# Attention kernel: q's low part and the denominators' sums moved from VectorE to GpSimd, the factor -1/16 split between q and k, two heads finished together

## The chip, the cores and the metric

The kernel runs on one core of a Trainium2 chip. The metric is the device time of one launch in microseconds. The engines are named as the profile names them: PE (TensorE), DVE (VectorE), ACT (ScalarE), POOL (GpSimd) and SP (SyncE, which here only issues DMAs).

## What is computed

The reference is attention with pooled queries, followed by a gated layer and a mixture of experts. The change touches attention only:

```python
# q, k, v: (2, 8, 1152, 64); 16 heads in all, 576 pooled queries each
q_pool = q.reshape(B, H, S // factor, factor, D).mean(axis=3)      # factor 2
scores = scale * np.matmul(q_pool, k.transpose(0, 1, 3, 2))        # scale 1/8
scores = scores - np.max(scores, axis=-1, keepdims=True)
attn = np.exp(scores)
attn = attn / (np.sum(attn, axis=-1, keepdims=True) + 1e-09)
return np.matmul(attn, v)
# then: gate = sigmoid(x @ w_gate); x = (gate * (x @ w_val)) @ w_out
# then: router with 8 normalisations, 8 experts of relu(x @ w1[e]) @ w2[e]
```

## The kernel before

**Precision.** Products run as fp32r (float32r) matmuls on split operands: each operand is written as a "hi" part, made by ACT as a plain copy, and a "lo" part, the rest, made by a subtraction. For scores, 64 channels fill only half of the 128 partitions, so k's tile `k_st` holds k_lo in rows 0 to 63 and k_hi in rows 64 to 127, q's tiles `q_hi` and `q_lo` hold q twice, and one product does two terms.

**Heads and tiles.** The 16 heads go in 8 pairs. A pair is 9 tiles of 128 queries (i = 0 to 8; tile 4, `COMMON`, holds 64 queries of each head, so its scores cost twice). For each tile PE makes scores against 1152 keys in three pieces, DVE takes their minimum (the scores are negative by the factor -1/16) in `part_min` and `nmax`, ACT exponentiates into `probs` with the row sums in `sums`, PE transposes `probs`, ACT and DVE write the transposed tile as `pT_hi` and `pT_lo`, and PE multiplies these with `v_st` for an older head (9 products a tile, 6 in tiles 4 to 6). The order on PE is written out: scores of tile g, transposes of tile g - 1, then the products with v.

**What else a pair needs.** For each head SP loads q, k (each twice, once for each half of the partitions) and v. POOL sums q's two rows (`q_sum`), makes k's low part (`split_k`), both parts of v (`split_v`) and, once a head's output is there, finishes it (`finish_head`): it adds the two halves of the output, multiplies by the reciprocals of the denominators and splits the product into x_hi and x_lo, four operations on 64 partitions. One half of the output has to change partitions first: SP copies it with a DMA into `o_other` (`shift`). The reciprocals go from `rcol` to DRAM with one DMA of 640 single elements (`store_recip`) and back, spread over 64 partitions, with another (`load_recip`, into `r_rows`), which waits for `r_stored`. `v_raw` is one buffer: `load_v` waits until POOL has split the head before (`v_split`). DVE makes `q_lo` (once in tile 1 and once in tile 6), and sums and inverts the denominators in tiles 0 and 5 (`reciprocals`).

All DMAs of SP go in program order through one queue; a wait ahead of one holds all those after it. The same holds for the instructions of POOL.

Of the kernel before, what the change touches and what calls it, by code (L numbers as in the profile page):

```python
# [21 lines left out]
PARTS = 128  # L22
# [10 lines left out]
QT = 5  # L33
# [17 lines left out]
WARM_UP, WARM_TILE = 26, 9  # L51
# [34 lines left out]
def build(nc, q, k, v, w_gate, w_val, w_out, w_router, w1, w2, out):  # L86
    with ExitStack() as ctx:
# [43 lines left out]
        with ExitStack() as s:  # L131
            def pair(name, shape, dt):
# [16 lines left out]
            o_other, r_rows, part_min, nmax, sums, den, rcol = allocate(s, [  # L149
# [6 lines left out]
                ("rcol", [PARTS, 2, QT], F32)])  # L156
# [80 lines left out]
        eps_set = sem("eps_set")  # L237
        const_step = sem("const_step")
# [11 lines left out]
        k_lo_done = [sem(f"k_lo_done{a}") for a in ("_first", "")]  # L250
        k_hi_done = sem("k_hi_done")
        q_hi_done = sem("q_hi_done")
        q_lo_done = sem("q_lo_done")
# [134 lines left out]

        def k_of(h, piece):
            k0, k1 = KPIECES[piece]  # L390
            return k_st[h % KRING][:, k0:k1], k_raw[h % 2][:, k0:k1]

        def q_cols(a):
            return slice(DIM * a, DIM * a + QLEN)

# [113 lines left out]
        def _(sp):  # L509
# [100 lines left out]
            sp.wait_ge(x_done, LAST)  # L610
# [49 lines left out]
        def _(pool):  # L660
# [5 lines left out]
            for a, pad in enumerate((slice(QLEN, QT * PARTS), slice(0, DIM))):  # L666
                for dst in (q_hi, q_lo):
                    nc.gpsimd.memset(f32(dst[a][:, pad]), 0.0).then_inc(const_done, 1)
            pool.wait_ge(const_done, 6)

            def sum_q(h):
                a = h % 2
                pool.wait_ge(q_loaded[a], 32 * (h // 2) + 32)
                if h >= 2:
                    pool.wait_ge(q_lo_done, h - 1)
                nc.gpsimd.tensor_tensor(q_sum[a][:], q_raw[a][:, 0], q_raw[a][:, 1], ALU.add).then_inc(q_summed[1], 1)

# [20 lines left out]
            def finish_head(h):  # L698
                a = h % 2
                own = o_all[h % ORING][rows_of(a), :]  # L700
                x_own = (rows_of(a), slice(h // 2 * QLEN, (h // 2 + 1) * QLEN))
                pool.wait_ge(o_shifted[a], 16 * (h // 2) + 16)
                nc.gpsimd.tensor_tensor(own, own, o_other[rows_of(a), :], ALU.add).then_inc(x_sum_done, 1)
                pool.wait_ge(x_sum_done, h + 1)
                pool.wait_ge(r_loaded[a], 16 * (h // 2) + 16)

                nc.gpsimd.tensor_tensor(x_hi[x_own], own, r_rows[rows_of(a), :], ALU.mult).then_inc(x_hi_done, 1)
                nc.gpsimd.tensor_tensor(own, own, r_rows[rows_of(a), :], ALU.mult).then_inc(x_scaled, 1)
                pool.wait_ge(x_hi_done, h + 1)
                pool.wait_ge(x_scaled, h + 1)  # L710
                nc.gpsimd.tensor_tensor(x_lo[x_own], own, f32(x_hi[x_own]), ALU.subtract).then_inc(x_done, 1)
# [14 lines left out]
            def pair_of_heads(p):  # L726
                h = 2 * p
                split_k(h + 1)
                split_v(h, 0)
                if p >= 1:  # L730
                    finish_head(h - 2)
                if h < LAST:
                    sum_q(h + 2)
                else:

                    pool.wait_ge(q_lo_done, NHEAD)
                    gv_chunk0()
                split_v(h + 1, 1)
                if p >= 1:

                    pool.wait_ge(v_split, h + 2)
                    finish_head(h - 1)
                    pool.wait_ge(x_done, h)
                if h < LAST:
                    split_k(h + 2)
                    sum_q(h + 3)

# [87 lines left out]
        def _(pe):  # L835
# [46 lines left out]
            def tile(g, pair, i):  # L882
                h = 2 * pair + (i >= COMMON)
                if i in (0, COMMON):
                    if g == 0:
                        pe.wait_ge(q_begin_lo_done, 1)
                    else:
                        pe.wait_ge(q_lo_done, h + 1)
                    pe.wait_ge(*k_there(h, 1))
                if g == Q_BEGIN // PARTS:  # L890
                    pe.wait_ge(q_lo_done, 1)
# [28 lines left out]

            pe.wait_ge(const_done, 6)


            warm(2, WARM_UP)
# [43 lines left out]
            def f1_first():  # L968
                pe.wait_ge(x_done, HEADS)
                for n, (f, blk) in enumerate(FIRST_F1):  # L970
                    if blk == 0:
                        pe.wait_ge(gv_split, f + 1)
                    if n == 2:
                        pe.wait_ge(x_done, LAST)
# [180 lines left out]
        def _(act):  # L1155
# [10 lines left out]
            def q_scaled(h, cols):  # L1166
                at = slice(q_cols(h % 2).start + cols.start, q_cols(h % 2).start + cols.stop)
                return nc.scalar.activation(q_hi[h % 2][:, at], q_sum[h % 2][:, cols], ACT.Copy, scale=-SCALE)

            def k_hi_part(h, piece):  # L1170
# [4 lines left out]
                copy(*k_of(h, piece)).then_inc(k_hi_done, 1)  # L1175
# [11 lines left out]
            def o_out(h, a, u):  # L1187
                cols = slice(u * QHALF, (u + 1) * QHALF)
                act.wait_ge(av_done, 2 * h + u + 1)
                if u == 0 and h >= ORING:  # L1190

                    act.wait_ge(x_done, (LAST + 1 if h >= LAST else h) - ORING + 1)
# [56 lines left out]
            for piece, done in enumerate((k_begin_loaded, k_loaded[0])):  # L1249
                k0, k1 = KPIECES[piece]  # L1250
                for half in range(2):
                    act.dma_start(k_raw[0][rows_of(half), k0:k1], k_dram[0][:, k0:k1]).then_inc(done, 16)
            act.wait_ge(q_begin_summed, 1)
# [184 lines left out]
        def _(dve):  # L1438
# [3 lines left out]
            def q_lo_part(h):  # L1442
                dve.wait_ge(q_hi_done, h + 1)
                q_part(h, slice(0 if h else Q_BEGIN, QLEN)).then_inc(q_lo_done, 1)

            def q_part(h, cols):
                a = h % 2
                at = slice(q_cols(a).start + cols.start, q_cols(a).start + cols.stop)
                return nc.vector.scalar_tensor_tensor(q_lo[a][:, at], q_sum[a][:, cols], -SCALE, f32(q_hi[a][:, at]),
                                                      ALU.mult, ALU.subtract)  # L1450
# [33 lines left out]

            def reciprocals(h, a):

                nc.vector.tensor_reduce(den[:, a], sums[:, COMMON * a:COMMON * a + QT], AX.X, ALU.add).then_inc(den_step, 1)
                dve.wait_ge(den_step, h + 1)
                if at_least(h, 2):
# [3 lines left out]
            def tile(g, pair, i):  # L1493
# [9 lines left out]
                if g == 1:  # L1503
                    q_lo_part(0)
                if i in (1, 6) and h < NHEAD - 1:
                    q_lo_part(h + 1)
# [5 lines left out]
                if i in (0, COMMON + 1) and h >= 1:  # L1512
                    reciprocals(h - 1, (h - 1) % 2)
# [3 lines left out]

            nc.vector.memset(sums[:, :, 2], EPS).then_inc(eps_set, 1)
# [6 lines left out]
            q_part(0, first).then_inc(q_begin_lo_done, 1)  # L1525
# [235 lines left out]
```

## Time and profile before

| | us |
|---|---|
| median of 3 runs (1264.41 to 1266.78) | 1266.24 |
| the profiled execution's own time | 1266.56 |
| its span in the trace (first to last instruction) | 1264.8 |
| attention's tiles, about | 9 to 271 |
| mean granted clock of TensorE | 0.999 |

The time outside the span is 1266.56 - 1264.8 = 1.76 us. Times in the trace are counted from the start of the span. The busy share of an engine counts its instructions; a matmul's end is modelled and lies over the start of the next one, so for PE the starts of successive tiles tell more than its busy time.

### The profile page before, as it was taken

The numbers are of one execution on the slowest core, as the hardware profiler recorded it, in microseconds if no ns is written. First come the engines' busy times: TensorE is split into PE (matmuls) and PEld (weight loads), VectorE is DVE, ScalarE is ACT, GpSimd is POOL, SyncE is SP. The second block draws the span as 40 slices with busy tenths as digits, with TensorE's granted clock in tenths as the row PEclk, the third lists the DMA queues.
The fourth block names the chain that finished last, engine by engine and source line by source line (L and its number), as shares of the span: only waits on it lengthen the run. The fifth ranks groups of instructions, "written<-read, shape, count | busy, mean of one in ns | idle before, by whom it ended". The sixth has DMA issues, their size and how long they took to land.

```text
span 1264.8 us, 19756 instructions
## 1 busy us (share of the span) xinstructions
PE 1247.0 (99%) x7538; PEld 1138.6 (90%) x7538; DVE 764.1 (60%) x1643; ACT 584.5 (46%) x1233; POOL 589.6 (47%) x449
## 2 busy tenths in 40 slices
PE   8999999999999999999999999999999999999998
PEld 7888888799999989999999999999999999999997
DVE  6998999982223232877575475466466466466443
ACT  6988988862323234543344233234234233233221
POOL 4678778841212247655245246246245245255221
PEclk9999999999999999999999999999999999999999
DMA  6887887212110232122122122122122122122112
GB/s 169 113 110 116 112 106 113 55 52 69 37 46 17 84 100 78 49 84 67 51 84 67 51 84 67 51 83 68 51 84 72 46 83 84 38 83 81 51 34 92
DMA packets 97752, 94.25 MB, mean 75 GB/s; under 512 B 14336, under 2 KB 72192, under 8 KB 97664
## 3 DMA queue, kind: packets, MB, share of 16 engines
q1 hardware_dynamic: 97344, 92.48, 31.3%
q8 instruction: 56, 0.92, 0.3%
q10 hardware_dynamic: 320, 0.59, 0.2%
q14 instruction: 32, 0.26, 0.1%
HBM read 88.59 MB, written 2.40 MB: 72 GB/s over the span
## 4 chain that ended last, share of the span: by engine, by line
PE 86%; DVE 9%; ACT 2%; DMA 1%; POOL 1%; issue 0%; SPq 0%; POOLq 0%; DVEq 0%
PE bank L986 11%; PE bank L988 11%; PE bank L987 11%; PE bank L1140 10%; PE bank L1141 10%; PE bank L1142 10%; DVE part_min L1498 4%; PE bank L963 4%; PE bank L964 4%; PE bank L965 4%; DVE pT_lo L1440 3%; PE bank L877 2%; PE bank L864 2%; PE bank L839 2%; PE bank L878 2%; ACT probs L1230 1%
## 5 line engine op out<-in xcount | busy, mean ns | idle before, releaser
L1617 DVE TENSOR_TENSOR c<-bank,c 128x256 f32<-128x256 f32 (+1 forms) x448 | 197.3, 457 | 280.6 <-PE bank L988 274.0
L797 POOL TENSOR_TENSOR w_lo<-w_raw,w_hi 128x512 fp32r<-128x512 f32 x128 | 163.6, 1299 | 287.7 <-ACT w_hi L1157 287.7
L1141 PE MATMUL bank<-w_lo,h_hi 128*128 128x512 f32 x576 | 224.8, 390 | 0.0
L1140 PE MATMUL bank<-w_hi,h_hi 128*128 128x512 f32 x576 | 224.8, 390 | 0.0
L1142 PE MATMUL bank<-w_hi,h_lo 128*128 128x512 f32 x576 | 224.1, 389 | 0.0
L1348 ACT ACTIVATE h_hi<-c 128x256 fp32r<-128x256 f32 (+1 forms) x256 | 112.5, 445 | 160.5 <-DVE c L1617 160.2
L1142 PEld LDWEIGHTS bank<-w_hi,h_lo 128*128 128x128 f32 x576 | 108.2, 188 | 23.0
L1140 PEld LDWEIGHTS bank<-w_hi,h_hi 128*128 128x128 f32 x576 | 108.2, 188 | 20.8
L1141 PEld LDWEIGHTS bank<-w_lo,h_hi 128*128 128x128 f32 x576 | 108.3, 188 | 20.0
L1157 ACT ACTIVATE c<-bank 128x256 f32<-128x256 f32 (+1 forms) x64 | 26.2, 410 | 214.2 <-PE bank L988 214.2
L1498 DVE TENSOR_REDUCE part_min<-bank 128x1 f32<-128x256 f32 (+2 forms) x216 | 112.7, 554 | 16.2 <-PE bank L878 13.2
L783 POOL TENSOR_TENSOR w_lo<-w_raw,w_hi 128x512 fp32r<-128x512 f32 x64 | 75.9, 1204 | 85.3 <-ACT w_hi L1157 85.3
L1608 DVE SCALAR_TENSOR_TENSOR h_lo<-c,h_hi 128x256 fp32r<-128x256 f32 (+1 forms) x256 | 114.4, 488 | 0.0
L987 PE MATMUL bank<-x_lo,w_hi 128*128 128x256 f32 (+1 forms) x384 | 113.7, 296 | 0.0
L986 PE MATMUL bank<-x_hi,w_hi 128*128 128x256 f32 (+1 forms) x384 | 113.4, 295 | 0.0
L988 PE MATMUL bank<-x_hi,w_lo 128*128 128x256 f32 (+1 forms) x384 | 113.3, 295 | 0.0
L1157 ACT ACTIVATE pT_hi<-bank 128x256 fp32r<-128x256 f32 (+2 forms) x216 | 102.2, 496 | 22.8 <-PE bank L839 21.6
L783 POOL TENSOR_TENSOR w_lo<-w_sum,w_hi 128x512 fp32r<-128x512 f32 x64 | 82.2, 1305 | 61.2 <-ACT w_hi L1157 61.2
L1230 ACT ACTIVATE probs<-bank,nmax 128x640 f32<-128x640 f32 (+1 forms) x144 | 105.4, 744 | 9.1 <-DVE nmax L1500 9.0
L1440 DVE TENSOR_TENSOR pT_lo<-bank,pT_hi 128x256 fp32r<-128x256 f32 (+2 forms) x216 | 108.6, 545 | 0.2
L1157 ACT ACTIVATE w_hi<-w_raw 128x1024 fp32r<-128x1024 f32 (+2 forms) x128 | 96.9, 781 | 4.6 <-PE bank L988 3.0
L877 PE MATMUL bank<-k_st,q_hi 128*128 128x256 f32 (+2 forms) x240 | 88.5, 383 | 10.0 <-ACT probs L1230 3.9
(146 smaller groups left out, 3033.2 us busy)
## 6 DMA issues: line engine op xcount, KB each, us to landing
w_raw<-in_moe_w SPq DMA_DIRECT2D x64, 512.0 KB, 3.5
w_raw<-in_moe_w SPq DMA_DIRECT2D x64, 256.0 KB, 3.1
q_raw<-in_q SPq DMA_DIRECT2D x30, 288.0 KB
k_raw<-in_k SPq DMA_DIRECT2D x30, 288.0 KB, 7.7
wo_raw<-in_moe_w_out SPq DMA_DIRECT2D x16, 384.0 KB, 3.4
v_raw<-in_v SPq DMA_DIRECT2D x16, 288.0 KB, 5.9
gv_raw<-in_moe_w_gate SPq DMA_DIRECT2D x12, 256.0 KB, 2.9
gv_raw<-in_moe_w_val SPq DMA_DIRECT2D x12, 256.0 KB, 3.2
```

Source lines behind the costliest of these rows:

```text
L783: return nc.gpsimd.tensor_tensor(w1_lo[m][:, to], src, f32(w1_hi[m][:, to]), ALU.subtract)
L797: ins = nc.gpsimd.tensor_tensor(w2_lo[:, u % 2, c], w2_raw[:, c], f32(w2_hi[:, u % 2, c]), ALU.subtract)
L986: nc.tensor.matmul(dst, wh, xh, start=start, stop=False)
L987: nc.tensor.matmul(dst, wh, xl, start=False, stop=False)
L988: return nc.tensor.matmul(dst, wl, xh, start=False, stop=stop)
L1140: nc.tensor.matmul(bank[:, 3 + i], hh, wh, start=first, stop=False)
L1141: nc.tensor.matmul(bank[:, 3 + i], hh, wl, start=False, stop=False)
L1142: mm = nc.tensor.matmul(bank[:, 3 + i], hl, wh, start=False, stop=last)
L1157: return nc.scalar.activation(dst, src, ACT.Copy)
L1440: return nc.vector.tensor_tensor(dst, src, f32(hi), ALU.subtract).then_inc(done, 1)
L1498: nc.vector.tensor_reduce(part_min[:, t, j:j + 1], scores(j), AX.X, ALU.min).then_inc(min_done, 1)
L1617: nc.vector.tensor_tensor(dst[:, 0:w], bank[:, (u + b) % 3, 0:w], other[:, 0:w], ALU.add).then_inc(done, 1)
```

## The change

1. POOL makes `q_lo`, on 64 partitions only (the low part of q is needed in rows 64 to 127 only, once the other rows are zero): `q_lo_part` moves from DVE to POOL. So that the subtraction needs no factor, -1/16 is put on q in rows 0 to 63 and on k in rows 64 to 127; ACT applies it in the hi copies from a tile of scales. Head 0's stays on DVE.
2. POOL adds the denominators' three parts (`denominators`, two operations on 128x5) and DVE waits for them (`den_done`) ahead of its reciprocals, now in tiles 8 and 1; ACT waits for them before it overwrites `sums`. The last two heads keep the sum on DVE.
3. POOL finishes both heads of a pair together on 128 partitions (`finish_pair`, four operations a pair in place of eight), after everything else of the pair. For that SP copies the odd head's upper half over (`move`, one more DMA a pair), and stores the even head's reciprocals directly ahead of loading them back.
4. The warm-up products of PE at the start are 36 (26 before) and wait for the two constants they read, not for all six.

```diff
-WARM_UP, WARM_TILE = 26, 9
+WARM_UP, WARM_TILE = 36, 9
...
         @block.sync
             def shift(h, a):
                 if h >= 2:
-                    sp.wait_ge(x_done, h - 1)
+                    sp.wait_ge(x_sum_done, h // 2)
                 sp.wait_ge(o_copied, 2 * h + 2)
...
+            def move(h):
+                sp.wait_ge(o_shifted[0], 16 * (h // 2) + 16)
+                sp.dma_start(o_all[(h - 1) % ORING][rows_of(1), :], o_all[h % ORING][rows_of(1), :]).then_inc(o_moved, 16)
...
             def load_recip(h, a):
                 if h >= 2:
-                    sp.wait_ge(x_done, h - 1)
+                    sp.wait_ge(x_done, h // 2)
                 sp.wait_ge(r_stored, 16 * h + 16)
...
             def pair_of_heads(p):
                 if p >= 1:
                     shift(h - 2, 0)
+                    store_recip(h - 2, 0)
                     load_recip(h - 2, 0)
-                    store_recip(h - 1, 1)
                 if h < LAST:
                     load_kq(h + 3)
...
+                if p >= 1:
+                    store_recip(h - 1, 1)
                 sp.wait_ge(v_split, h + 1)
                 load_v(h + 1)
                 if p >= 1:
                     shift(h - 1, 1)
+                    move(h - 1)
                     load_recip(h - 1, 1)
                 if h < LAST:
                     sp.wait_ge(v_split, h + 2)
                     load_v(h + 2)
-                    store_recip(h, 0)
...
         @block.gpsimd
+            def q_lo_part(h):
+                a = h % 2
+                at = (rows_of(1), q_cols(a))
+                pool.wait_ge(q_hi_done, h + 1)
+                nc.gpsimd.tensor_tensor(q_lo[a][at], q_sum[a][rows_of(1)], f32(q_hi[a][at]),
+                                        ALU.subtract).then_inc(q_lo_done[1], 1)
+                pool.wait_ge(*q_there(h))
+            def denominators(h):
...
+                pool.wait_ge(exp_done, 2 * (PAIR * (h // 2) + COMMON * (1 + a) + 1))
...
+                nc.gpsimd.tensor_tensor(den[:, a], part[0], part[1], ALU.add).then_inc(den_step, 1)
+                pool.wait_ge(den_step, h + 1)
+                nc.gpsimd.tensor_tensor(den[:, a], den[:, a], part[2], ALU.add).then_inc(den_done, 1)
...
             def pair_of_heads(p):
                 h = 2 * p
+                if p >= 1:
+                    denominators(h - 1)
                 split_k(h + 1)
                 split_v(h, 0)
-                if p >= 1:
-                    finish_head(h - 2)
+                pool.wait_ge(v_split, h + 1)
+                q_lo_part(h + 1)
                 if h < LAST:
                     sum_q(h + 2)
...
                 split_v(h + 1, 1)
-                if p >= 1:
-                    finish_head(h - 1)
...
                 if h < LAST:
                     split_k(h + 2)
+                    denominators(h)
                     sum_q(h + 3)
+                    pool.wait_ge(q_summed[1], h + 3)
+                    q_lo_part(h + 2)
+                if p >= 1:
+                    finish_pair(p - 1)
...
         @block.scalar
             def tile(g, pair, i):
                 act.wait_ge(nmax_done, g + 1)
+                if i in (0, COMMON) and pair >= 1:
+                    act.wait_ge(den_done, 2 * pair - (i == 0))
...
         @block.vector
             def tile(g, pair, i):
-                if i in (1, 6) and h < NHEAD - 1:
-                    q_lo_part(h + 1)
...
-                if i in (0, COMMON + 1) and h >= 1:
-                    reciprocals(h - 1, (h - 1) % 2)
+                if i == 1 and pair >= 1:
+                    reciprocals(2 * pair - 1, 1)
+                if i == (8 if h < LAST else COMMON + 1):
+                    reciprocals(2 * pair, 0)
```

The order of SP's DMAs in one pair of the middle, before, from the even head's shift of the pair before on (`r_dram<-rcol` stores the reciprocals, `r_rows<-r_dram` loads them back):

```order
L536 DMA o_other<-o_all 64x576 [waits o_copied,x_done]
L554 DMA r_rows<-r_dram 64x576 [waits r_stored,x_done]
L547 DMA r_dram<-rcol 128x5x1 [waits r_done,r_loaded1]
L513 DMA q_raw<-in_q 64x1152 [waits q_summed]
L513 DMA q_raw<-in_q 64x1152
L517 DMA k_raw<-in_k 64x1152 [waits k_lo_done]
L517 DMA k_raw<-in_k 64x1152
L529 DMA v_raw<-in_v 128x576 [waits v_split]
L536 DMA o_other<-o_all 64x576 [waits o_copied,x_done]
L554 DMA r_rows<-r_dram 64x576 [waits r_stored,x_done]
L529 DMA v_raw<-in_v 128x576 [waits v_split]
L547 DMA r_dram<-rcol 128x5x1 [waits r_done,r_loaded0]
```

The same place of SP's program now:

```order
L549 DMA o_other<-o_all 64x576 [waits o_copied,x_sum_done]
L565 DMA r_dram<-rcol 128x5x1 [waits r_done,r_loaded0]
L572 DMA r_rows<-r_dram 64x576 [waits r_stored,x_done]
L525 DMA q_raw<-in_q 64x1152 [waits q_summed]
L525 DMA q_raw<-in_q 64x1152
L529 DMA k_raw<-in_k 64x1152 [waits k_lo_done]
L529 DMA k_raw<-in_k 64x1152
L565 DMA r_dram<-rcol 128x5x1 [waits r_done,r_loaded1]
L541 DMA v_raw<-in_v 128x576 [waits v_split]
L549 DMA o_other<-o_all 64x576 [waits o_copied,x_sum_done]
L554 DMA o_all<-o_all 64x576 [waits o_shifted0]
L572 DMA r_rows<-r_dram 64x576 [waits r_stored,x_done]
```

The even head's store, which stood at the end of a pair (last row before), now stands one row ahead of the load that waits for it, and the odd head's store now stands between the loads of q and k and the load of v.

POOL's instructions of one pair before, from the odd head's `split_v` on:

```order
L693 TENSOR_TENSOR v_st<-v_raw,ones 128x9x64 [waits av_done,v_loaded]
L695 TENSOR_TENSOR v_st<-v_raw,v_st 128x9x64 [waits v_hi_done]
L703 TENSOR_TENSOR o_all<-o_all,o_other 64x576 [waits o_shifted1,v_split]
L707 TENSOR_TENSOR x_hi<-o_all,r_rows 64x576 [waits r_loaded1,x_sum_done]
L708 TENSOR_TENSOR o_all<-o_all,r_rows 64x576
L711 TENSOR_TENSOR x_lo<-o_all,x_hi 64x576 [waits x_scaled,x_hi_done]
L682 TENSOR_TENSOR k_st<-k_raw,k_st 64x640 [waits k_hi_done,x_done]
L682 TENSOR_TENSOR k_st<-k_raw,k_st 64x512 [waits k_hi_done]
L676 TENSOR_TENSOR q_sum<-q_raw 128x576 [waits q_lo_done,q_loaded1]
```

The same place of POOL's program now:

```order
L733 TENSOR_TENSOR v_st<-v_raw,ones 128x9x64 [waits av_done,v_loaded]
L735 TENSOR_TENSOR v_st<-v_raw,v_st 128x9x64 [waits v_hi_done]
L722 TENSOR_TENSOR k_st<-k_raw,k_st 64x640 [waits k_hi_done]
L722 TENSOR_TENSOR k_st<-k_raw,k_st 64x512 [waits k_hi_done]
L714 TENSOR_TENSOR den<-sums 128x5 [waits r_done,exp_done]
L716 TENSOR_TENSOR den<-den,sums 128x5 [waits den_step]
L696 TENSOR_TENSOR q_sum<-q_raw 128x576 [waits q_lo_done,q_loaded1]
L703 TENSOR_TENSOR q_lo<-q_sum,q_hi 64x576 [waits q_hi_done,q_summed]
L745 TENSOR_TENSOR o_all<-o_all,o_other 128x576 [waits o_shifted1,o_moved,o_shifted0,q_lo_done]
L749 TENSOR_TENSOR x_hi<-o_all,r_rows 128x576 [waits r_loaded1,r_loaded0,x_sum_done]
L750 TENSOR_TENSOR o_all<-o_all,r_rows 128x576
L753 TENSOR_TENSOR x_lo<-o_all,x_hi 128x576 [waits x_scaled,x_hi_done]
```

The four operations that finish a head now stand behind k's split and q's sum, and the low part of the next even head's q stands behind all of v, k, the denominators and q's sum.

## Rows read from the trace of the kernel before

**Rows 1.** The page: PE's busy time, share of the span, instructions.

```profile
PE 1247.0 (99%) x7538; PEld 1138.6 (90%) x7538; DVE 764.1 (60%) x1643; ACT 584.5 (46%) x1233; POOL 589.6 (47%) x449
```

**Rows 2.** The chain that ended last, 162 to 169 us: start, us, what.

```profile
163.23 1.77 DVE q_lo L1449
...
167.41 0.89 ACT probs L1230 x2
...
168.35 0.39 PE bank L877
```

**Rows 3.** Timeline of DVE: start, us, instruction; q_lo at two places.

```profile
145.28 0.75 DVE L1449 SCALAR_TENSOR_TENSOR q_lo<-q_sum,q_hi 128x576 fp32r<-128x576 f32 x1
163.15 1.85 DVE L1449 SCALAR_TENSOR_TENSOR q_lo<-q_sum,q_hi 128x576 fp32r<-128x576 f32 x1
```

**Rows 4.** Timeline of PE: first score product of tiles, [idle before <-releaser].

```profile
23.38 0.36 PE L877 MATMUL bank<-k_st,q_hi 128*128 128x256 f32 x1
55.42 0.34 PE L877 MATMUL bank<-k_st,q_hi 128*128 128x256 f32 x1
142.50 0.32 PE L877 MATMUL bank<-k_st,q_hi 128*128 128x256 f32 x1
145.85 0.31 PE L877 MATMUL bank<-k_st,q_hi 128*128 128x256 f32 x1
152.79 0.34 PE L877 MATMUL bank<-k_st,q_hi 128*128 128x256 f32 x1
157.01 0.38 PE L877 MATMUL bank<-k_st,q_hi 128*128 128x256 f32 x1
252.92 0.33 PE L877 MATMUL bank<-k_st,q_hi 128*128 128x256 f32 x1
```

**Rows 5.** Timeline of POOL, pair 4 (odd head).

```profile
158.46 1.43 POOL L693 TENSOR_TENSOR v_st<-v_raw,ones 128x576 fp32r<-128x576 f32 x1 [4.97 <-DMA v_raw<-in_v]
159.97 1.42 POOL L695 TENSOR_TENSOR v_st<-v_raw,v_st 128x576 fp32r<-128x576 f32 x1
161.47 1.41 POOL L703 TENSOR_TENSOR o_all<-o_all,o_other 64x576 f32<-64x576 f32 x1
...
167.91 2.79 POOL L682 TENSOR_TENSOR k_st<-k_raw,k_st 64x640 fp32r<-64x640 f32 x2
```

**Rows 6.** Timeline of POOL at the start: head 0's v.

```profile
24.40 1.42 POOL L695 TENSOR_TENSOR v_st<-v_raw,v_st 128x576 fp32r<-128x576 f32 x1
```

**Rows 7.** Timeline of SP's queue, pairs 4, 6 and 7: DMA issues.

```profile
142.72 0.38 SPq L547 DMA_DIRECT2D r_dram<-rcol  x1
143.15 1.17 SPq L513 DMA_DIRECT2D q_raw<-in_q  x2
144.37 1.24 SPq L517 DMA_DIRECT2D k_raw<-in_k  x2
145.65 0.58 SPq L529 DMA_DIRECT2D v_raw<-in_v  x1
...
226.91 0.38 SPq L547 DMA_DIRECT2D r_dram<-rcol  x1
233.98 0.38 SPq L539 DMA_DIRECT2D gv_raw<-in_moe_w_gate  x1
...
241.65 0.37 SPq L547 DMA_DIRECT2D r_dram<-rcol  x1
242.07 0.52 SPq L539 DMA_DIRECT2D gv_raw<-in_moe_w_gate  x1
```

**Rows 8.** The page's DMA issues: count, KB each, median us to landing.

```profile
gv_raw<-in_moe_w_gate SPq DMA_DIRECT2D x12, 256.0 KB, 2.9
```

**Rows 9.** DMA, window 226.8 to 236.8 us: issues, KB each, us to landing.

```profile
gv_raw<-in_moe_w_gate SPq DMA_DIRECT2D x1, 256.0 KB, 5.1
```

**Rows 10.** DMA, window 233 to 240 us: GB/s in 40 equal slices.

```profile
GB/s 0 0 0 0 0 0 0 0 0 0 0 32 29 41 0 0 0 0 0 94 0 0 0 9 0 29 29 64 222 331 348 345 337 354 342 336 193 45 4 0
```

**Rows 11.** DMA, window 241 to 246 us: issues, KB each, us to landing.

```profile
gv_raw<-in_moe_w_gate SPq DMA_DIRECT2D x1, 256.0 KB, 11.6
```

**Rows 12.** Windows, 0 to 20 us: busy us of each engine, PEclk, DMA.

```profile
0.00:20.00 20.00, 15.19 (x90) 13.26 (x90) 10.88 (x24) 10.40 (x23) 5.36 (x14) 0.91 0.91 220
```

**Rows 13.** Who SP waited for, 40 to 260 us: total, times, longest.

```profile
SPq L535 <- ACT o_all L1157: 56.0, 10, 9.7
SPq L529 <- POOL v_st L695: 37.8, 9, 7.9
```

More of the change, by code:

```diff
@@ L394, in q_cols, with q_there @@
             return slice(DIM * a, DIM * a + QLEN)
+        def q_there(h):
+            return q_lo_done[h > 0], h if h else 1
         def k_there(h, pieces):
@@ L666, in _ @@
             for a, pad in enumerate((slice(QLEN, QT * PARTS), slice(0, DIM))):
-                for dst in (q_hi, q_lo):
-                    nc.gpsimd.memset(f32(dst[a][:, pad]), 0.0).then_inc(const_done, 1)
+                nc.gpsimd.memset(f32(q_lo[a][:]), 0.0).then_inc(const_done, 1)
+                nc.gpsimd.memset(f32(q_hi[a][:, pad]), 0.0).then_inc(const_done, 1)
             pool.wait_ge(const_done, 6)
@@ L674, in sum_q @@
                 if h >= 2:
-                    pool.wait_ge(q_lo_done, h - 1)
+                    pool.wait_ge(*q_there(h - 2))
                 nc.gpsimd.tensor_tensor(q_sum[a][:], q_raw[a][:, 0], q_raw[a][:, 1], ALU.add).then_inc(q_summed[1], 1)
+            def q_lo_part(h):
[6 more added lines that the diff above has]
+            def denominators(h):
+                a = h % 2
+                part = [sums[:, COMMON * a:COMMON * a + QT, n] for n in range(3)]
+                pool.wait_ge(exp_done, 2 * (PAIR * (h // 2) + COMMON * (1 + a) + 1))
+                if h >= 2:
+                    pool.wait_ge(r_done, h - 1)
+                nc.gpsimd.tensor_tensor(den[:, a], part[0], part[1], ALU.add).then_inc(den_step, 1)
+                pool.wait_ge(den_step, h + 1)
+                nc.gpsimd.tensor_tensor(den[:, a], den[:, a], part[2], ALU.add).then_inc(den_done, 1)
             def split_k(h):
@@ L695, in split_v, with finish_pair @@
                 nc.gpsimd.tensor_tensor(lo, v_raw[:], f32(hi), ALU.subtract).then_inc(v_split, 1)
[L698 to L711, printed above, removed]
+            def finish_pair(p):
+                own = o_all[2 * p % ORING]
+                x_own = (slice(None), slice(p * QLEN, (p + 1) * QLEN))
+                pool.wait_ge(o_shifted[0], 16 * p + 16)
+                pool.wait_ge(o_shifted[1], 16 * p + 16)
+                pool.wait_ge(o_moved, 16 * p + 16)
+                nc.gpsimd.tensor_tensor(own[:], own[:], o_other[:], ALU.add).then_inc(x_sum_done, 1)
+                pool.wait_ge(x_sum_done, p + 1)
+                pool.wait_ge(r_loaded[0], 16 * p + 16)
+                pool.wait_ge(r_loaded[1], 16 * p + 16)
+                nc.gpsimd.tensor_tensor(x_hi[x_own], own[:], r_rows[:], ALU.mult).then_inc(x_hi_done, 1)
+                nc.gpsimd.tensor_tensor(own[:], own[:], r_rows[:], ALU.mult).then_inc(x_scaled, 1)
+                pool.wait_ge(x_hi_done, p + 1)
+                pool.wait_ge(x_scaled, p + 1)
+                nc.gpsimd.tensor_tensor(x_lo[x_own], own[:], f32(x_hi[x_own]), ALU.subtract).then_inc(x_done, 1)
             def gv_lo_part(f, a):
@@ L919, in warm @@
                     nc.tensor.transpose(bank[:, b, 0:PARTS], ones[:], ident[:])
+            pe.wait_ge(const_done, 2)
+            warm(2, WARM_UP)
             pe.wait_ge(const_done, 6)
-            warm(2, WARM_UP)
             all_tiles(tile)
@@ L1174, in k_hi_part @@
                     act.wait_ge(k_loaded[h % 2], 32 * (h // 2) + 32)
-                copy(*k_of(h, piece)).then_inc(k_hi_done, 1)
+                nc.scalar.activation(*k_of(h, piece), ACT.Copy, scale=split_scale[:, 0:1]).then_inc(k_hi_done, 1)
             def p_hi(g, j):
@@ L1440, in lo_part, with first_q_lo @@
                 return nc.vector.tensor_tensor(dst, src, f32(hi), ALU.subtract).then_inc(done, 1)
[L1442 to L1450, printed above, removed]
+            def first_q_lo(cols, done):
+                lo_part(q_lo[0][rows_of(1), cols], q_sum[0][rows_of(1), cols], q_hi[0][rows_of(1), cols], done)
             def split_first_k(piece):
@@ L1503, in tile @@
                 if g == 1:
-                    q_lo_part(0)
-                if i in (1, 6) and h < NHEAD - 1:
-                    q_lo_part(h + 1)
+                    dve.wait_ge(q_hi_done, 1)
+                    first_q_lo(slice(Q_BEGIN, QLEN), q_lo_done[0])
                 if h == NHEAD - 1 and i == 6:
@@ L1524, in _ @@
             dve.wait_ge(q_begin_hi_done, 1)
-            q_part(0, first).then_inc(q_begin_lo_done, 1)
+            dve.wait_ge(const_done, 6)
+            first_q_lo(first, q_begin_lo_done)
             split_first_k(0)
```

44 lines of the change are left out of this document (28 added, 16 removed).

## The prediction

> **What bounds the kernel now.** I read the page first. It shows PE busy for 99% of the span [rows 1], which would leave nothing to gain, but a matmul's end there is modelled. So I took the chain of waits through attention. It goes DVE, ACT, PE once a tile, and in tile 6 of a pair it runs through DVE's q_lo: 1.77 us of it, then the minimum, then the exponentials that free the scores' banks, then PE's next scores [rows 2]. DVE's timeline shows why the piece is dear: the same subtraction takes 0.75 us at one place, where POOL stands idle, and 1.85 us at another, where POOL works [rows 3]. PE's tile starts say what a pair costs: from tile 4 of pair 1 (55.42) to tile 4 of pair 7 (252.92) are 197.50 us, 32.92 a pair. PE unhindered needs 145.85 - 142.50 = 3.35 for a tile and 157.01 - 152.79 = 4.22 for tile 4, so 4.22 + 8 x 3.35 = 31.0 a pair [rows 4]. Some 1.9 us a pair are stalls, nearly all behind q_lo. Last, POOL and SP: POOL waits 4.97 us for the odd head's v [rows 5], whose load was issued at 145.65, behind a store of reciprocals at 142.72 and four loads [rows 7]. SP itself waits mostly for ACT's copies of the output and for POOL's v; no wait for a stored reciprocal is among its large ones [rows 13].
>
> **The change, part by part.**
>
> *q_lo and the denominators' sums leave DVE.* This removes the stalls: at best each pair falls to 31.0. From pair 0 to 1 that is 32.04 - 31.0 = 1.0 us (55.42 - 23.38 = 32.04), and 6 x 1.92 = 11.5 for the rest, 12.5 in all.
>
> *The first pair.* POOL makes head 1's q_lo behind the split of head 0's v, which ends at 24.40 + 1.42 = 25.8 [rows 6]. One more operation of 576 columns at 1.42 [rows 5] ends at 27.3; PE wants it for tile 4 at 23.38 [rows 4]. That costs 3.9 us, once. All later work is pushed.
>
> *The denominators on POOL.* No row shows a POOL operation of 5 columns. Two dependent ones cost between 0 and 2.8 us (two of 576 columns); I take 0.4, near the lower end since there are a hundredth of the columns.
>
> *finish_pair.* An operation on 64 partitions takes 1.41 and one on 128 takes 1.42 [rows 5], so four for eight save POOL some 5.9 us a pair, against two q_lo (2.8) and the sums (0.8). POOL is lighter by 2.3 us a pair. That is not where its end is set, however.
>
> *SP's order.* The even head's store now stands directly ahead of the load that waits for it, and everything behind is held: four loads of q and k, the odd head's store, and the odd head's v. So the time of a store matters, and it can be read from what is queued behind it. A load of gv lands 2.9 us after issue as a rule [rows 8]. Issued 7.07 us behind a store (233.98 against 226.91), with nothing between, it took 5.1 and landed 12.2 us after the store's issue [rows 7, 9]; its data begin to flow in the 29th slice, at 237.9, 11.0 after the store [rows 10]. Issued 0.42 us behind a store it took 11.6 and landed 12.0 after the store [rows 7, 11]. Two loads issued at such different times land at one distance from the store: the store blocks the queue. It is through at the earliest about 12.2 - 2.9 = 9.3 us after its issue, at the latest when data flow at 11.0. I take 9.5 for its landing (bounds 8 and 11), and for a v queued right behind it 11.5 (bounds 10.9, which is 9.3 and a good 1.5 for the transfer, and 12.2).
>
> A rule of the Trainium skill says otherwise (DMA: Bandwidth & Descriptors, "Anatomy of one DMA"): a DMA costs about 2.0 us and its bytes, of which this one has 2.5 KB. By that rule the two stores would cost some 14 us less than I count, and the second rival below would be the outcome. The trace disagrees with it for this store: 12.2 us for a load behind one, not 5. The page itself warns that completion can be surprisingly long where the target is HBM.
>
> *The loop that this closes.* Take t = 0 where POOL ends the q_lo of a pair's even head, for which PE's tile 0 waits. POOL's next operation is finish_pair's sum, 1.5. SP's shift waits for it (`x_sum_done`): issued, +0.5 = 2.0. Store, +9.5 = 11.5. Load of the reciprocals 0.6, four loads 2.4 (143.15 to 145.65 is 2.5 for four [rows 7]): 14.5. The odd head's store is issued and v directly behind; v lands 11.5 later, at 26.0. POOL then splits v, 161.47 - 158.46 = 3.0, splits k 2.8, adds the denominators 0.4, sums q 1.4 and makes the next even head's q_lo 1.4 [rows 5]: 35.0. The rest of POOL's pair (finish_pair to 5.9, denominators, k, v, q_lo, q's sum, all done by 15) lies in the shadow of v's load.
>
> So POOL and SP have a period of 35.0, where PE could do 31.0 and does 32.92 now. PE's tile 0 waits for q_lo some 4 us a pair. Six pairs, from pair 1 to pair 7, cost 6 x (35.0 - 32.92) = +12.5.
>
> *What costs nothing.* ACT's scales from a tile: six copies a pair; the exponential, which has a per-row operand too, takes 0.89 in the chain with its share of a second piece [rows 2], so I bound the operand's cost by 0 and 0.05 each, 0.3 a pair, under PE's wait; without that wait it would count on ACT. The `move` and the second shift are issued while v's load is under way, and finish_pair needs them after 35. DVE's wait for the denominators in tile 8: POOL has them at 35.0 - 2.8 = 32.2, a little after DVE's slot at 31, so DVE stands for a microsecond or so; behind it are pT_lo and the reciprocals, but PE waits for q_lo until 35 anyway. ACT's wait in tiles 0 and 4 is met by then. The warm-up: the clock's mean in the first 20 us is 0.91 [rows 12], so 1.8 us of full speed are missing there; a better bridged start gives back between 0 and 1 us, and I take 0.
>
> *Sum.* +3.9 - 1.0 + 12.5 = +15.4. The profiled execution took 1266.56, so 1282.0; it lies 0.3 above the median, and against the median 1266.24 I get 1281.6. I say 1281.
>
> **The rivals.**
>
> *Stores at their bounds.* With 11 and 12.2 and 0.8 for the sums the period is 37.6, +28 on six pairs, and the time 1297. With 8 and 10.9 it is 32.9, +0, and the time 1269, from the start's 3.9 less the 1.0 of the first pair. For the upper end speaks that the store would now land with fewer loads around it, which says nothing of its own time; both readings of it are in an almost empty queue.
>
> *Not slower but faster: the queue isn't the bound.* If the first store lands by 5.6 us (the point from which it decides: 3.9 us less than counted brings the loop under 31.1), PE sets the pace at 31.0. Then the sum is 3.9 - 12.5 = -8.6, 1258. For it: what is queued behind a store may be held longer than the store's own semaphore takes, so `r_stored` could come well before 9.3; the trace has no row of its landing. Against it: v is still queued behind the second store, so one of the two costs is measured as I use it, and the first alone must fall by 3.9. The rule of the skill named above would give this too.
>
> *No change.* The loop comes out at 32 to 33 and eats the start's loss and the gain alike: first store at 7.5 and v at 11 give 32.5, and 1266.24 + 3.9 - 1.0 - 2.5 = 1267.
>
> **How the numbers follow.** Slower through the loop, 0.73, of which 0.07 above 1293; own range 1269 to 1297. No change, 0.08. Faster, 0.19. A measurement of this kernel tells 0.2% (2.5 us) from no change. So faster 0.19, same 0.08, slower 0.73. The range leaves out most of the faster case and the far end of the stores' bounds: 1259 to 1293.
>
> **What would show it.** In the profile after: DVE's q_lo gone but for head 0's; PE's tile 4 of pair 0 at about 27; tile starts 3.35 apart within a pair and one gap of 4 us a pair ahead of tile 0, put down to POOL's q_lo; tile 4's period 35; SP waiting 9.5 us a pair for the first store and the v load landing 11.5 after issue; POOL idle about 11 us before the odd head's v. The prediction is wrong if SP's wait between store and load is under 6 us, if POOL's q_lo is never what PE waits for after pair 0, or if tile 4's period is near 31.

## The result: 1290.06 us, 1.9% slower

The changed kernel takes 1290.06 us (median of 4 runs, 1288.6 to 1293.02) against 1265.91 for the kernel before beside it: ratio 1.0195, 95% interval 1.0174 to 1.0216. Forecast were 1281, a range of 1259 to 1293, and slower.

The page of the changed kernel, the line of busy times and the chain by engine:

```profile
span 1288.1 us, 19802 instructions
...
PE 1254.0 (97%) x7548; PEld 1152.1 (89%) x7548; DVE 749.2 (58%) x1618; ACT 586.3 (46%) x1233; POOL 572.6 (44%) x464
...
PE 78%; DMA 11%; POOL 4%; ACT 2%; SPq 2%; issue 2%; DVE 0%; POOLq 0%; ACTq 0%; DVEq 0%
```

PE's share fell from 99% [rows 1] to 97%, and 11% of the chain that ended last is now DMA (1% before): transfers that someone waits for. DVE and POOL are both busy for less than before. Everything is in attention, so PE's timeline comes next: the first score product of some tiles, with the wait ahead of it.

```profile
27.53 0.54 PE L920 MATMUL bank<-k_st,q_hi 128*128 128x256 f32 x1 [4.07 <-POOL q_lo L703]
...
60.06 0.34 PE L920 MATMUL bank<-k_st,q_hi 128*128 128x256 f32 x1
...
81.25 0.38 PE L920 MATMUL bank<-k_st,q_hi 128*128 128x256 f32 x1 [3.49 <-POOL q_lo L703]
...
86.19 0.28 PE L920 MATMUL bank<-k_st,q_hi 128*128 128x256 f32 x1
...
151.92 0.58 PE L920 MATMUL bank<-k_st,q_hi 128*128 128x256 f32 x1 [3.36 <-POOL q_lo L703]
...
157.75 0.28 PE L920 MATMUL bank<-k_st,q_hi 128*128 128x256 f32 x1
...
186.95 0.39 PE L920 MATMUL bank<-k_st,q_hi 128*128 128x256 f32 x1 [1.66 <-POOL q_lo L703]
...
273.45 0.34 PE L920 MATMUL bank<-k_st,q_hi 128*128 128x256 f32 x1
```

27.53, 60.06 and 273.45 are tile 4 of pairs 0, 1 and 7; the others are tile 0 of a pair and, at 86.19 and 157.75, the tile after it. The spans differ by 1288.1 - 1264.8 = 23.3 us, and these rows, beside [rows 4], divide it:

| stretch | before | after | difference |
|---|---|---|---|
| to tile 4 of pair 0 | 23.38 | 27.53 | +4.15 |
| to tile 4 of pair 1 | 32.04 | 32.53 | +0.49 |
| six pairs | 197.50 | 213.39 | +15.89 |
| from there to the end | 1011.88 | 1014.65 | +2.77 |

A pair takes 213.39 / 6 = 35.57 on average. Why POOL's q_lo is late in each is in POOL's and SP's timelines of pair 3, up to tile 0 of pair 4 (151.92). POOL first:

```profile
128.09 1.42 POOL L703 TENSOR_TENSOR q_lo<-q_sum,q_hi 64x576 fp32r<-64x576 f32 x1
129.59 1.44 POOL L696 TENSOR_TENSOR q_sum<-q_raw 128x576 f32<-128x576 f32 x1
142.91 1.42 POOL L733 TENSOR_TENSOR v_st<-v_raw,ones 128x576 fp32r<-128x576 f32 x1 [11.88 <-DMA v_raw<-in_v]
144.41 1.43 POOL L735 TENSOR_TENSOR v_st<-v_raw,v_st 128x576 fp32r<-128x576 f32 x1
145.80 2.81 POOL L722 TENSOR_TENSOR k_st<-k_raw,k_st 64x640 fp32r<-64x640 f32 x2
148.57 0.19 POOL L714 TENSOR_TENSOR den<-sums 128x5 f32<-128x5 f32 x1
148.84 0.20 POOL L716 TENSOR_TENSOR den<-den,sums 128x5 f32<-128x5 f32 x1
148.99 1.40 POOL L696 TENSOR_TENSOR q_sum<-q_raw 128x576 f32<-128x576 f32 x1
150.47 1.39 POOL L703 TENSOR_TENSOR q_lo<-q_sum,q_hi 64x576 fp32r<-64x576 f32 x1
```

SP's queue in the same pair:

```profile
117.53 0.48 SPq L549 DMA_DIRECT2D o_other<-o_all  x1
118.12 0.53 SPq L565 DMA_DIRECT2D r_dram<-rcol  x1
128.29 0.45 SPq L572 DMA_DIRECT2D r_rows<-r_dram  x1
128.80 1.22 SPq L525 DMA_DIRECT2D q_raw<-in_q  x2
130.06 1.23 SPq L529 DMA_DIRECT2D k_raw<-in_k  x2
131.79 0.39 SPq L565 DMA_DIRECT2D r_dram<-rcol  x1
132.24 0.50 SPq L541 DMA_DIRECT2D v_raw<-in_v  x1
```

Between store (118.12) and load back (128.29) lie 10.17 us in which SP issues nothing. v goes out at 132.24 and is there at 142.91. POOL stands for 11.88 us, then works 9.0 us without a pause to the q_lo that tile 0 waits for.

The slow load of v by itself is not new. The odd head's v takes 10.6 to 12.3 us from issue to landing here (pairs 1 to 6) and took 10.1 to 14.1 in the kernel before. New are SP's stand ahead of its issue, and PE's wait for an operation of POOL that comes after v's split.

### The profile page after: what moved, and what is told of

It reads as the page before. It is cut to its first block, busy times and chain, and to the rows that moved or that the text cites. A ratio compares the mean times of both kernels' runs of the same rounds, so it can differ in the third digit from the quotient of the medians.

```text
span 1288.1 us, 19802 instructions
## 1 busy us (share of the span) xinstructions
PE 1254.0 (97%) x7548; PEld 1152.1 (89%) x7548; DVE 749.2 (58%) x1618; ACT 586.3 (46%) x1233; POOL 572.6 (44%) x464
## 4 chain that ended last, share of the span: by engine, by line
PE 78%; DMA 11%; POOL 4%; ACT 2%; SPq 2%; issue 2%; DVE 0%; POOLq 0%; ACTq 0%; DVEq 0%
PE bank L1028 11%; PE bank L1030 11%; PE bank L1029 11%; PE bank L1182 10%; PE bank L1183 10%; PE bank L1184 10%; DMA v_raw<-in_v 5%; DMA r_dram<-rcol 4%; PE bank L1005 4%; PE bank L1006 4%; PE bank L1007 4%; POOL k_st L722 1%; ACT probs L1276 1%; DMA gv_raw<-in_moe_w_val 1%; POOL v_st L735 1%
```

## The experiments

Ratios are to the kernel before, run beside (1265.7 to 1266.2 us). "Period" is the distance between the tiles 4 of neighbouring pairs, from PE's timeline; its mean is over the six pairs from pair 1 to 7. Periods and waits are those of the one profiled run. Experiments 2, 3, 4, 7 and 8 ran once each, so they have no interval; 15 runs of the kernel before went from 1263.03 to 1268.15.

**1. The even head's load back moved behind all else of its half** (so SP doesn't stand behind the store ahead of its loads; the store stays where it is). Not shown in the diff: the semaphore of the stores is split in two, one for each head of a pair, so that a load can wait for its own store.

```diff
                 if p >= 1:
                     shift(h - 2, 0)
                     store_recip(h - 2, 0)
-                    load_recip(h - 2, 0)
...
                     move(h - 1)
+                    load_recip(h - 2, 0)
                     load_recip(h - 1, 1)
```

> The changed kernel with the even head's reciprocals loaded back at the end of SP's pair, behind the second shift and the move, so that SP stands in no wait for a store ahead of the loads of q, k and v (the stores' semaphore is split in two, one for each head of a pair). Theory A, the loop of SP's wait, the queue and POOL: the stretch from tile 4 of pair 1 to tile 4 of pair 7 falls from 35.6 a pair to 31 to 32.5, and the time from 1290 to between 1264 and 1270. Rival B, POOL's new order by itself (q_lo behind v, k, the sums and q's sum) is what makes PE wait: at least 35 a pair stays, 1287 or more.

1272.56 us, ratio 1.0049 (1.0032 to 1.0066); mean period 33.10, between 31.7 and 35.3. Taking SP's stand out from ahead of the loads gives back 17.5 us of 24: the loop of the prediction was the cause of most of it. The gain is smaller than expected (1264 to 1270, and 31 to 32.5 a pair). POOL still waits 64.8 us in all for v (79.4 in the changed kernel), and the other store is still ahead of v.

**2. The odd head's store put behind the load of v.**

```diff
-                if p >= 1:
-                    store_recip(h - 1, 1)
                 sp.wait_ge(v_split, h + 1)
                 load_v(h + 1)
                 if p >= 1:
+                    store_recip(h - 1, 1)
                     shift(h - 1, 1)
```

> The changed kernel with only the odd head's store moved behind the load of v. SP's wait of 8 to 10 us for the even head's store stays. Theory A: v lands 5 to 7 us after its issue instead of 10 to 12 (four loads are ahead of it, no store), the loop becomes 30 to 31, less than PE's 31 plus what the clock costs, so 31 to 32.5 a pair and 1264 to 1271. If only the wait on SP mattered and not the store ahead of v: 35 a pair, 1287.

1275.44 us (one run); periods 32.55, 31.49, 31.32, 37.76, 30.98, 37.97, 31.03, mean of the last six 33.43: four near 31, two near 38. Expected were 31 to 32.5 a pair and 1264 to 1271, with v landing 5 to 7 us after its issue. The odd head's v takes 9.1, 6.6, 9.8, 9.0, 13.0 and 7.9 in pairs 1 to 6, where stores in runs (experiment 3) leave it at 4.5 to 6.1. So the store *behind* v holds it too, though not always by much. SP's queue, and POOL's wait for the v of 13.0:

```profile
192.95 0.59 SPq L541 DMA_DIRECT2D v_raw<-in_v  x1
193.64 0.38 SPq L565 DMA_DIRECT2D r_dram<-rcol  x1
```

```profile
205.99 1.43 POOL L732 TENSOR_TENSOR v_st<-v_raw,ones 128x576 fp32r<-128x576 f32 x1 [14.07 <-DMA v_raw<-in_v]
```

v was issued 0.69 us ahead of the store and took 13.0 us. So a store doesn't only block what stands behind it in its queue. Why this v took 13.0 and another in the same place 6.6 was not found.

**3. The store in runs.** Everything stays in its place, but each partition writes its 5 reciprocals as one run of 20 bytes, not as 5 single elements. They come back in another order, so output rows are scaled by other rows' denominators; the amount of work is the same.

```diff
-                sp.dma_start(r_dram[a].rearrange("(t p) -> p t", p=PARTS), rcol[:, a, :],
+                sp.dma_start(r_dram[a].rearrange("(p t) -> p t", p=PARTS), rcol[:, a, :],
```

> The changed kernel with the reciprocals stored as 128 runs of 20 bytes instead of 640 elements of 4 bytes; order and waits as they are. The elements' order in DRAM is another, so the output's rows are scaled by other rows' denominators. If the number of elements makes a store take 8 to 12 us, it lands in 2 to 4 us, SP's wait for it falls to that, and the pair to 31 to 32.5: 1264 to 1270. If a store to DRAM and back takes that long whatever its elements: nothing moves, 1288 to 1291.

1261.0 us (one run), faster than the 1264 to 1270 that were expected; mean period 30.97. The page's DMA view, window 40 to 250 us (issues, KB each, median us to landing):

```profile
v_raw<-in_v SPq DMA_DIRECT2D x13, 288.0 KB, 4.5
...
r_dram<-rcol SPq DMA_DIRECT2D x14, 2.5 KB, 3.3
```

Same bytes, same order, same queue: the store lands in 3.3 us and six pairs run at PE's pace of 31.0. So the single elements (640 pieces of 4 bytes against 128 of 20) are the whole loss of the six pairs, and all the rest of the change fits into 31.0. Whether their number or their size counts was not separated.

**4. Pair 0's q_lo ahead of the split of v.**

```diff
                 split_k(h + 1)
+                if p == 0:
+                    q_lo_part(h + 1)
                 split_v(h, 0)
-                pool.wait_ge(v_split, h + 1)
-                q_lo_part(h + 1)
+                if p >= 1:
+                    pool.wait_ge(v_split, h + 1)
+                    q_lo_part(h + 1)
```

> The changed kernel with POOL making head 1's q_lo ahead of the split of head 0's v, in the first pair alone. It touches only the start: PE's tile 4 of pair 0 starts at 24.6 instead of 27.5, the pairs behind it keep 35.6, the time falls by 3, to 1287. If the rest of the first pairs had slack to take the 4 us up, the time stays at 1290.

1285.54 us (one run). Tile 4 of pair 0 starts at 25.29 (27.53), with 1.24 us of wait left (4.07), and the way to pair 1 takes 30.98 (32.53). The later pairs stay at 35.8.

**5. Experiments 1, 2 and 4 together.**

> The changed kernel with both of SP's orders mended at once (the even head's reciprocals loaded back at the end of the pair, the odd head's store behind the load of v) and head 1's q_lo ahead of head 0's split of v. Theory A, refined by the runs so far (a store holds everything queued behind it for 8 to 12 us, and there are two in a pair): only the even head's store is now ahead of the odd head's v, which lands by 20 of a pair's 31 us, so all pairs run at 31 to 31.5 and the time is 1256 to 1260. If both stores in the same queue still push the loads of the next pair out, single pairs of 35 or more stay and the time is 1265 or more.

1265.76 us, ratio 1.0004 (0.9988 to 1.0019); mean period 31.93. Order alone brings the changed kernel level with the one before, and not to the 1256 to 1260 that were expected; nor does its profiled run show the pairs of 35 or more of the other expectation (30.99 to 33.05). Its runs spread widely, from 1261.86 to 1271.98 (10 runs); the period is that of the profiled run, the fastest of them. POOL still waits 57.8 us for v there, and the odd head's v takes 8.1 to 14.2 us to land. That small shifts decide how badly a store and v's load meet would explain the spread; it was not shown.

**6. Experiments 1 and 4, with the stores issued by ACT** (in tiles 0 and 2, from ACT's own queue; SP issues none).

```diff
+                act.wait_ge(r_done, h + 1)
+                act.dma_start(r_dram[a].rearrange("(t p) -> p t", p=PARTS), rcol[:, a, :],
+                              allow_slow_non_contiguous=True).then_inc(r_stored[a], 16)
```

> The changed kernel with both stores issued from ACT's queue (in tiles 0 and 2) instead of SP's, reciprocals loaded back at the end of SP's pair, head 1's q_lo early. If a store holds only what is behind it in its own queue: v lands 3 to 6 us after issue, 31.0 a pair, 1256 to 1259, with 0.4 us of ACT for each issue. If it holds the DMA engines themselves, whoever issued it, v still lands 10 us and more after issue where a store is under way, and pairs of 33 to 36 stay: 1265 to 1275.

1272.21 us, ratio 1.0049 (1.0035 to 1.0063); mean period 32.50. Another queue doesn't help: it is slower than experiment 5, within the 1265 to 1275 expected if a store holds more than its own queue. ACT issues a store, SP a v 0.26 us later, and POOL gets it 11.7 us after that:

```profile
183.65 0.37 ACTq L1239 DMA_DIRECT2D r_dram<-rcol  x1
```

```profile
183.91 0.33 SPq L541 DMA_DIRECT2D v_raw<-in_v  x1
```

```profile
195.57 1.43 POOL L723 TENSOR_TENSOR v_st<-v_raw,ones 128x576 fp32r<-128x576 f32 x1 [8.68 <-DMA v_raw<-in_v]
```

**7. The kernel before, its stores in runs** (edit and altered output as in 3). Is the gain of experiment 3 only that of a faster store?

> The kernel before with its reciprocals stored as 128 runs of 20 bytes (the output's rows are then scaled by other rows' denominators). Before, the stores weren't on the path, by my reading: the stalls came from q_lo on VectorE. Then v lands early but the pairs stay at 32.3 to 33, and the time between 1261 and 1266. If the stores were behind the stalls of before too, it falls to 31.0 a pair, 1253.

1272.46 us (one run): slower than the kernel before, and outside what was expected; mean period 33.61 (32.92). SP's loads and copies land in time (the odd head's v in 6.8 to 8.1 us, 10.1 to 14.1 before), and that is the harm. The two q_lo of pair 4 in DVE's timeline, beside [rows 3], and POOL's operation next to the first:

```profile
148.65 1.42 POOL L703 TENSOR_TENSOR o_all<-o_all,o_other 64x576 f32<-64x576 f32 x1
...
148.76 1.93 DVE L1449 SCALAR_TENSOR_TENSOR q_lo<-q_sum,q_hi 128x576 fp32r<-128x576 f32 x1
...
167.83 1.90 DVE L1449 SCALAR_TENSOR_TENSOR q_lo<-q_sum,q_hi 128x576 fp32r<-128x576 f32 x1
```

In the kernel before, POOL was standing at the first of them (145.28), waiting for the shifted half of the output, and at another place q_lo came just ahead of POOL:

```profile
98.49 0.75 DVE L1449 SCALAR_TENSOR_TENSOR q_lo<-q_sum,q_hi 128x576 fp32r<-128x576 f32 x1
...
98.62 1.91 POOL L703 TENSOR_TENSOR o_all<-o_all,o_other 64x576 f32<-64x576 f32 x1
...
146.25 1.41 POOL L703 TENSOR_TENSOR o_all<-o_all,o_other 64x576 f32<-64x576 f32 x1 [1.03 <-DMA o_other<-o_all]
```

Now the half is there, POOL's sum starts at 148.65, and q_lo, 0.11 us behind it, takes 1.93. It ends 0.62 after POOL's sum (150.69 against 150.07), about the 0.75 that it takes alone. Where q_lo comes first it takes 0.75 and POOL's operation 1.91 in place of 1.42 (98.49 and 98.62). So the two do not share: the one that starts second is held for about as long as the first still runs. The median of all 17 q_lo goes from 0.752 to 1.624 us. The slow stores had been paid back in part.

**8. Experiment 3 with q_lo back on DVE**, on 64 partitions, in tiles 1 and 6 (output altered as in 3).

> The changed kernel with stores in runs of 20 bytes (output as in the run before with such stores) and q_lo back on VectorE, on 64 partitions, in tiles 1 and 6. The run with stores in runs and q_lo on GpSimd took 30.96 a pair. If q_lo on VectorE was the cause of the stalls of before, the stalls return: 0.3 to 1.5 us at each, 32 to 33 a pair, and the time is 5 to 10 above 1261 less 3 to 4 of the start, where head 1's q_lo isn't late any more: 1263 to 1268. If they were due to something else, 31.0 stays and it is 1257.

1264.99 us (one run), mean period 32.40 against 30.97 in experiment 3. With the store out of the way, moving q_lo to POOL is worth 1.43 us a pair (on DVE the two take 0.76 and 0.99). Over the whole run it is 4.0 us and not 8.6, for with q_lo on DVE tile 4 of pair 0 starts 3.8 us earlier (24.01 against 27.83).

**9. A version that computes everything:** the changed kernel with experiment 4's edit, and the reciprocals turned by DVE ahead of the store (a 32x32 transpose), so that four DMAs write 5 runs of 128 bytes each. The waits that count the stores go by 64 a head instead of 16.

```diff
-                sp.wait_ge(r_done, h + 1)
-                sp.dma_start(r_dram[a].rearrange("(t p) -> p t", p=PARTS), rcol[:, a, :],
-                             allow_slow_non_contiguous=True).then_inc(r_stored, 16)
+                sp.wait_ge(r_turned, h + 1)
+                for b in range(4):
+                    sp.dma_start(r_dram[a].rearrange("(t b j) -> b t j", b=4, j=32)[b],
+                                 rT[32 * b:32 * b + QT, a]).then_inc(r_stored, 16)
...
+                    nc.vector.transpose(rT[:, a], rcol[:, a]).then_inc(r_turned, 1)
```

> A kernel that computes everything: the changed kernel, in which the first q_lo is made ahead of the first split of v, and each head's 640 reciprocals are turned by VectorE (a 32x32 transpose of the tile, padded to 32 columns) and stored as four DMAs of 5 partitions with 128 bytes a run, in place of one DMA of 640 elements. Theory that only the slow store, and v's load behind it, holds the pair: the stores land in 2 to 4 us as those in runs did (3.3), v's loads in under 6, the periods come to 31.0 us with one on the way in of 31 to 32, the wait of TensorE for q_lo is gone but in the first pair, and the time is 1256 to 1261 us, faster than the kernel before. Rival: three more issues on SP a head (0.4 us each) and a transpose more on VectorE ahead of the store cost as much as the elements did; periods of 32 to 33 and 1266 to 1272 us. Rival: the small DMAs are held as the large one is (over 8 us each in a row): periods of 35 and more, 1285 us.

1255.98 us (1255.55 to 1256.35, 5 runs), ratio 0.9917 (0.9903 to 0.993): 0.8% faster than the kernel before and clear of its runs, at the fast end of what was expected (1256 to 1261). The transpose costs 0.21 us of DVE a head, and the four issues 1.44 to 1.83 us of SP where one took 0.39 to 0.90. PE's timeline, tile 4 of pairs 1 and 7:

```profile
56.09 0.33 PE L926 MATMUL bank<-k_st,q_hi 128*128 128x256 f32 x1
...
241.96 0.33 PE L926 MATMUL bank<-k_st,q_hi 128*128 128x256 f32 x1
```

(241.96 - 56.09) / 6 = 30.98. Who SP waited for, 40 to 260 us, in this kernel (total, times, longest):

```profile
SPq L550 <- ACT o_all L1205: 92.3, 12, 10.4
...
SPq L574 <- DMA r_dram<-rT: 6.2, 6, 1.6
...
SPq L575 <- DMA r_dram<-rT: 0.9, 1, 0.9
```

The same view of the changed kernel:

```profile
SPq L571 <- DMA r_dram<-rcol: 76.8, 9, 10.0
SPq L572 <- DMA r_dram<-rcol: 17.2, 2, 9.5
```

94 us of standing for stores have become 7, and SP is ahead of its work again, waiting for ACT as it did before [rows 13].

## Why the prediction was right, and by how much it was off

**The loop** was right in mechanism and nearly in size. Pair 3 by its steps, from the end of q_lo (tile 0 starts at 116.08) to tile 0 of pair 4: shift 1.5 (2.0 with its issue forecast, 2.04 measured to the store), store to load back 9.5 forecast (10.17 here; 8.25, 8.92, 8.39, 8.76, 10.01 and 8.55 in the other six pairs, mean of all seven 9.0), from there to the odd head's store 3.0 (3.5 here, of which 0.43 lies just ahead of the store and is put down to no wait; 3.1 in pairs 1, 2, 4, 5 and 6), v 11.5 (11.12 from the store to its use), POOL to q_lo 9.0 (9.0). Sum 35.0 forecast, 35.84 measured, and (258.67 - 81.25) / 5 = 35.48 from tile 0 of pair 2 to that of pair 7. Experiments 1 and 3 show it from both ends: with SP's stand behind the loads 33.1, without the slow store 30.97.

**What should show it** did: DVE makes only head 0's q_lo, PE's waits ahead of tile 0 are put down to POOL's q_lo, and POOL is idle 10.85 to 11.94 us ahead of the odd head's v (11 forecast), in pairs 2 to 6, and 15.81 in pair 1, the first with stores. PE's waits came out smaller than the 4 us a pair of the forecast, 2.9. **The denominators' sums**: 0.4 forecast, 148.57 to 148.99 = 0.42 measured, from the start of the first to that of q's sum. **The first pair**: +3.9 forecast, +4.15 measured; q_lo ran from 26.09, and experiment 4 takes 2.2 of it back with one line. **The warm-up** was taken at 0: the granted clock of the first 20 us rose from 0.91 to 1.00, yet the tile ahead of tile 4 starts at 20.10 against 19.98. The first scores start later (10.31 against 8.95), and their tile is shorter by as much (3.19 against 4.29).

**The step that was mis-sized is the gap on PE**, counted as the wait alone. After a wait the next tile is slow too. Windows of the changed kernel, the tile behind three waits and one undisturbed (busy us of PE, PEld, DVE, ACT, POOL; then PEclk, DMA):

```profile
81.25:86.20 4.95, 4.95 (x25) 4.71 (x26) 3.15 (x7) 2.72 (x8) 4.70 (x4) 0.66 0.40 76
116.08:121.02 4.94, 4.94 (x25) 4.64 (x26) 3.22 (x7) 2.14 (x6) 4.69 (x4) 0.65 0.37 69
151.92:157.75 5.83, 5.83 (x25) 5.53 (x25) 3.22 (x7) 2.82 (x8) 5.58 (x5) 0.54 0.32 56
157.75:161.00 3.25, 3.25 (x27) 3.12 (x26) 2.78 (x8) 2.38 (x6) 3.17 (x6) 1.00 0.00 0
```

PE had waited 3.49, 2.34 and 3.36 us for q_lo ahead of the first three. (A wait of 4.49 is followed by a tile of 6.17 at 0.50, one of 2.15 by 4.95 at 0.66.) A tile of 3.35 then takes 4.94 to 5.83 at a granted clock of 0.54 to 0.66, so part of it at the lower of the clock's two levels (1.2 GHz) instead of the upper (2.4 GHz). Behind the wait of 1.66 (186.95) the tile takes 3.35 at a clock of 1.00. In the loop the slow tile takes the place of part of the wait: instead of a gap of 4 us a pair PE's waits for q_lo are 17.5 us in six, 2.9 each. In the way from pair 0 to pair 1, where nothing else binds, it shows in full: tile 4 takes 5.82 (27.53 to 33.35) instead of 4.22, so 31.0 + 1.6 = 32.6 where 31.0 was forecast and 32.53 came. Experiment 4, whose wait is 1.24, has 30.98 there. That is 1.5 us of the 8 by which the sum fell short. A rule of the Trainium skill (TensorE: Matmul & The Clock Gate, "What's actually happening") says that TensorE starts cold again after idling. The rows behind waits of 2.15 us and more agree with it, and the prediction should have priced the gap so.

**The end of attention** was missing from the sum: +2.77. ACT needs a piece of gv, whose load SP issues only after the stand of the last pair (store 260.71, load back 269.26). ACT's timeline, and what PE waited for next:

```profile
280.48 1.06 ACT L1199 ACTIVATE gv_hi<-gv_raw 128x1024 fp32r<-128x1024 f32 x1 [1.70 <-DMA gv_raw<-in_moe_w_val]
```

```profile
283.02 0.39 PE L920 MATMUL bank<-k_st,q_hi 128*128 128x256 f32 x1 [1.76 <-ACT probs L1276]
```

So PE waited 1.76 us, where the tile of the kernel before started without a wait, and the next tile took 4.31 at a granted clock of 0.60, where it took 3.31 before. The gv piece was late twice: issued at 270.41 (242.64 before), and 10.0 us on its way. A store was issued 0.60 us behind it; the piece issued 0.63 us ahead of it took 4.5.

The rest of the difference is in the six pairs: 35.57 for 35.0, and 3.4 us. The loop itself, from tile 0 of pair 1 (46.66) to that of pair 7 (258.67), took 35.34 a pair, 2.0 us over the forecast in six. The other 1.4 is the clock again: from tile 0 to tile 4 pair 1 takes 13.40, with no wait ahead of it, and pair 7 takes 14.78. In all: 0.25 + 1.5 + 3.4 + 2.8 = 7.9 (23.3 measured, 15.4 forecast), and about half of it, 1.5 + 1.4 + 1.0, is the slow tile behind a wait.

**"The store blocks the queue"** was right as a price and too narrow as a mechanism. Experiments 2 and 6 show that a store holds a load issued ahead of it, and one in another queue. So what it takes up is shared by both queues. The Trainium skill (DMA: Bandwidth & Descriptors, "Issuing engines are not separate DMA queues") says that all DMAs run on the same 16 engines and interleave; experiment 6 agrees, with 11.7 us for a v behind ACT's store. How the pieces of two DMAs take turns was not tried, so why a store is so slow and holds the others stays open. The 2.0 us that the prediction set against its own count stand in a section of the Trainium skill (DMA: Bandwidth & Descriptors, "Anatomy of one DMA") on DMAs that GpSimd issues; here SP issues them. The store took 8.25 us and more, and 3.3 once it was written in runs.

**The rivals.** Stores at their bounds: 8 and 11 held the measured 8.25 to 10.17. No change came only by other orders (experiment 5). Faster: what leaves DVE was put at 1.92 a pair, and with fast stores the pair falls by 1.95 (32.92 to 30.97). Of this the move of q_lo is 1.43 (experiment 8); 30.97 is PE's own pace, so the rest can't be read as the price of anything else. The rival's condition, a store that lands by 5.6 us, was not met; experiments 3 and 9 set it up, and gave 1261.0 and 1255.98 where 1258 was worked out.

## What to carry to other kernels

Price a DMA by its pieces, not its bytes, and read the price from what is queued beside it; here a store of single elements held loads on either side and in either queue. Where an edit moves a DMA directly ahead of its own consumer, follow the whole program of the issuing engine behind it. Before you take out a slow step, look for who ran faster because another engine stood still: experiment 7 lost 6 us that way. And no order of the slow stores that was tried came out faster than the kernel before; the change as a whole paid only once the store was short.

## What the runs showed of the hardware

- In the changed kernel 640 pieces of 4 bytes take 8.25 to 10.2 us from issue to the next DMA behind their semaphore; 128 pieces of 20 bytes, the same 2.5 KB, land in 3.3 us (median).
- A load of 288 KB that meets such a store takes up to 14.2 us (experiment 5): 10.6 to 12.3 right behind it in its queue, 6.6 to 13.0 with the store 0.6 to 1.1 us behind it (experiment 2), and 9.4 to 14.2 with the stores on another engine's queue (experiment 6). Its median beside stores in runs is 4.5.
- DVE's subtraction of two operands from SBUF on 128x576 takes 0.75 us alone and up to 1.95 when it starts inside an operation of POOL. When it starts first, POOL's next operation takes 1.91 to 1.95 instead of 1.42.
- TensorE's tile after waits of 2.15 to 4.49 us ran at a granted clock between 0.71 and 0.50 and took 1.6 to 2.8 us longer; after a wait of 1.66 it took 3.35 as ever. After one of 1.76 at the end of attention, behind a tile that was itself held up, it took 1.0 longer.
